# Attention by pairs of heads: scores with keys on partitions, row maxima in a pass of their own

**Trace summary.** One profiled execution on the slowest core, in us unless ns is written; L12 is line 12 of the kernel. 1 busy time (PEld: TensorE's weight loads), 2 busy tenths in 40 slices (PEclk: granted clock), 3 DMA queues, 4 the chain that ended last, 5 costly groups with the idle time before them and its releaser, 6 DMA issues.

```text
span 666.1 us, 13459 instructions
## 1 busy us (share of the span) xinstructions
PE 602.5 (90%) x3686; PEld 516.4 (78%) x3686; DVE 464.9 (70%) x1205; ACT 282.7 (42%) x721; POOL 337.7 (51%) x369
## 2 busy tenths in 40 slices
PE   4888998899989899999999999999999854999994
PEld 3767676667666699899899899899899743777673
DVE  3798989898989512258658648748748754579992
ACT  3676777676767521212211211211211225278651
POOL 6899899989998411112212212212213213268785
PEclk9899999999999999999999999999999985999998
DMA  6244444454444040110100110110111511997810
GB/s 183 79 139 145 148 126 142 139 153 121 147 128 129 19 153 1 51 44 2 64 32 2 57 39 0 47 48 0 38 58 44 241 63 27 339 368 287 328 37 23
DMA packets 31960, 69.77 MB, mean 105 GB/s; under 512 B 9069, under 2 KB 13293, under 8 KB 28736
## 3 DMA queue, kind: packets, MB, share of 16 engines
q1 hardware_dynamic: 30080, 67.04, 29.9%
q0 software_dynamic: 1856, 2.44, 1.2%
HBM read 59.80 MB, written 11.44 MB: 107 GB/s over the span
## 4 chain that ended last, share of the span: by engine, by line
PE 72%; POOL 10%; issue 6%; DVE 5%; DMA 2%; ACT 1%; POOLq 1%; SPq 1%; DVEq 1%; ACTq 0%
PE psS L1265 33%; PE psT L1306 7%; PE psT L1186 6%; PE psT L1345 6%; PE psS L1345 6%; POOL prob L523 4%; PE psS L1306 4%; POOL WL L528 4%; PE psO L1171 4%; PE psS L1151 2%; PE psS L1152 2%; POOL KH L510 1%; DVE WH L875 1%; PE psS L1340 1%; DVE PT L870 1%
## 5 line engine op out<-in xcount | busy, mean ns | idle before, releaser
L577 POOL TENSOR_TENSOR hL<-hmax,hH 128x384 fp32r<-128x384 f32 x36 | 43.8, 1216 | 210.6 <-ACT hH L749 210.6
L1265 PE MATMUL psS<-xsH,WH 128*128 128x384 f32 x432 | 146.2, 338 | 2.2 <-DVE xsL L919 2.0
L1265 PE MATMUL psS<-xsH,WL 128*128 128x384 f32 x432 | 145.1, 336 | 0.0
L1265 PE MATMUL psS<-xsL,WH 128*128 128x384 f32 x432 | 145.1, 336 | 0.0
L523 POOL TENSOR_SCALAR prob<-prob,rinv 128x576 f32<-128x576 f32 (+4 forms) x160 | 102.4, 654 | 21.0 <-DVE rinv L859 20.4
L928 DVE SCALAR_TENSOR_TENSOR dot_junk<-xo,w9b 128x512 bf16<-128x512 f32 x135 | 104.9, 832 | 0.0
L671 ACT ACTIVATE prob<-psS,nmax 128x576 f32<-128x576 f32 (+4 forms) x160 | 82.2, 527 | 44.5 <-DVE nmax L865 44.5
L1186 PE MATMUL psT<-ident,prob 128*128 128x128 f32 x480 | 77.5, 289 | 24.0 <-POOL prob L523 23.3
L1186 PEld LDWEIGHTS psT<-ident,prob 128*128 128x128 f32 x480 | 53.2, 144 | 49.8 <-DVE PT L870 25.1
L1265 PEld LDWEIGHTS psS<-xsH,WH 128*128 128x128 f32 x432 | 81.4, 188 | 3.0 <-issue 2.2
L1265 PEld LDWEIGHTS psS<-xsL,WH 128*128 128x128 f32 x432 | 81.5, 189 | 0.2
(11 more groups left out here) (163 smaller groups left out, 1073.9 us busy)
## 6 DMA issues: line engine op xcount, KB each, us to landing
raw<-wexp SPq DMA_DIRECT2D x24, 1024.0 KB, 5.9
kd<-kT SPq DMA_DIRECT2D x64, 144.0 KB, 2.9
qd<-qT SPq DMA_DIRECT2D x64, 144.0 KB, 2.9
wst<-wpack SPq DMA_DIRECT2D x16, 384.0 KB, 3.2
out<-xo SPq DMA_DIRECT2D x18, 256.0 KB, 2.1
x_rows<-xo SPq DMA_DIRECT2D x18, 256.0 KB, 2.3
vd<-v_main SPq DMA_DIRECT2D x32, 128.0 KB, 2.0
w9b<-w SPq DMA_DIRECT2D x1, 2304.0 KB, 9.0
```

The source lines that it names most:

```text
L1265: last = pe.matmul(psS[:, m, 0:TB], w_up(wb, m, kc, j), xb[:, kc, :], start=(kc == 0 and r == 0), stop=(kc == DC - 1 and r == 2))
```

**Old kernel.**

| | us |
|---|---|
| three timed runs | 666.0, 668.82, 669.03 |
| the profiled execution, its own time | 667.9 |
| its span in the profile | 666.1 |
| TensorE busy in the span | 602.5 |
| VectorE / ScalarE / GpSimd busy | 464.9 / 282.7 / 337.7 |
| granted TensorE clock, mean of the span | 0.976 of full speed |
| one pair of heads in the steady attention, from one start of scores to that of the second head after it (120.18 to 133.60) | 13.42 |

**Task.**

```python
# B, H, S, D = 4, 8, 576, 64; block = 64
scores = (1 / sqrt(D)) * (q @ k.transpose(0, 1, 3, 2))
scores = where(pos[:, None] // 64 >= pos[None, :] // 64, scores, -1e9)
scores = scores - scores.max(-1)
attn = exp(scores)
attn = attn / (attn.sum(-1) + 1e-9)
x = attn @ v                       # -> [2304, 512]
x = maximum(maximum(x @ w1, x @ w2), x @ w3) @ w_out
# then: a skip score, a gate over 8 experts, and for each kept token
# x + gate * relu(x @ w1[e]) @ w2[e] for its best expert e
```

**Change tried.** The attention now goes by pairs of heads, one head on partitions 0 to 63 and the other on 64 to 127.

- A pass of its own computes rough scores with queries on partitions, from the high parts alone, one matmul of contraction 64 per head and tile, for the row maxima. VectorE takes these, for both heads in one instruction. TensorE turns the 12 columns of maxima, VectorE copies them out, and two DMAs put them as rows into `SH`.
- The scores are computed again with keys on partitions, in four matmuls of contraction 64 per head and piece: high x high, high x low, low x high, and `sel` x `SH`, which subtracts the maxima and sets the mask. The two heads' matmuls alternate and write different PSUM banks.
- ScalarE's exp writes the probabilities with keys on partitions, with no transposes, no row sums, no copies out of PSUM, four instructions per pair.
- The product with v takes the probabilities as weights and v with a column of ones (65 columns) as the moving operand, so that the sums come in column 65. VectorE multiplies x by the reciprocal sums, TensorE turns x (5 transposes per pair), ScalarE copies it out.
- GpSimd splits q and `KL`; the pass over the probabilities is gone. q and k are loaded once and not twice.

```diff
--- before
+++ after
@@ -35,30 +35,34 @@
 QT = 5
-QS0 = [0] + [P * j - BLOCK for j in range(1, QT)]
-QW = [BLOCK] + [P] * (QT - 1)
 KEYS = [BLOCK + P * j for j in range(QT)]
-POFF = [P * j * (j + 1) // 2 for j in range(QT)]
-S_PARTS = {4: [(192, 0), (512, 320)], 3: [(1024, 0)], 2: [(1536, 0)], 1: [(0, 0)], 0: [(1856, 0)]}
-MIN_N = 192
-PCOLS = P * QT * (QT + 1) // 2
-GROUPS = [(4, 1), (3,), (2, 0)]
-TILE_ORDER = [j for g in GROUPS for j in g]
-GROUP_END = [2, 3, 5]
+NMX = QT + 1
+MAX_UNITS = [[(0, 4, 0, 512, 4)],
+             [(0, 4, 512, 576, 5), (64, 3, 0, 448, 3)],
+             [(0, 2, 0, 320, 2), (320, 1, 0, 192, 1)],
+             [(0, 0, 0, 64, 0)]]
+ST_UNITS = [[(0, 0, 0, 512)],
+            [(0, 0, 512, 576), (64, 1, 128, 576)],
+            [(0, 2, 256, 576), (320, 3, 384, 576)],
+            [(0, 4, 512, 576)]]
+NST = 4
+ST_COL = [0, 512, 1024, 1536]
+ST_LEN = [512, 512, 512, 64]
+KOFF = [0, 576, 1024, 1344, 1536]
+HCOLS = 1600
+VC = HD + 1
+QPAD = BLOCK + SEQ
+KPAD = QT * P
 XC = 192
-QCUT = 2 * XC
-UNITS = [(4, 0, 4), (4, 4, 1), (3, 0, 4), (2, 0, 3), (1, 0, 2), (0, 0, 1)]
-NU = len(UNITS)
-PV_JOBS = [[(0, 0, 0), (1, 384, 0), (1, 384, 1), (0, 64, 1), (1, 384, 2)],
-           [(1, 384, 3), (0, 192, 2), (1, 448, 4), (0, 320, 3)]]
-PV_LAST_KEY = [3, 4]
+XP = SEQ // XC
+VALUE_TILES = [(4, 2), (3, 1, 0)]
...
@@ -125,17 +129,22 @@
         a = ab.enter_context(ExitStack())
         qd = [sb(f"qd{t}", [P, SEQ], F32, a) for t in range(2)]
         kd = [sb(f"kd{t}", [P, SEQ], F32, a) for t in range(2)]
-        QS = [sb(f"QS{t}", [P, SEQ], F32R, a) for t in range(2)]
-        KH = [sb(f"KH{t}", [P, SEQ], F32R, a) for t in range(2)]
-        KL = [sb(f"KL{t}", [P, SEQ], F32R, a) for t in range(2)]
-        vd = [sb(f"vd{t}", [P, QT, HD], F32, a) for t in range(2)]
+        QH, QL, KH, KL = [], [], [], []
+        for t in range(2):
+            QH.append(sb(f"QH{t}", [P, QPAD], F32R, a))
+            QL.append(sb(f"QL{t}", [P, SEQ], F32R, a))
+            KH.append(sb(f"KH{t}", [P, KPAD], F32R, a))
+            KL.append(sb(f"KL{t}", [P, KPAD], F32R, a))
+        SH = [sb(f"SH{t}", [P, QPAD], F32R, a) for t in range(2)]
+        sel = sb("sel", [P, QT, P], F32R, a)
         wst = sb("wst", [P, WCOLS], F32, a)
-        prob = [sb(f"prob{t}", [P, PCOLS], F32, a) for t in range(2)]
-        PT = [sb(f"PT{t}", [P, QT, SEQ], F32, a) for t in range(2)]
-        nmax = [sb(f"nmax{t}", [P, QT], F32, a) for t in range(2)]
-        sums = [sb(f"sums{t}", [P, QT], F32, a) for t in range(2)]
-        sums_eps = [sb(f"sums_eps{t}", [P, QT], F32, a) for t in range(2)]
-        rinv = [sb(f"rinv{t}", [P, QT], F32, a) for t in range(2)]
+        vd = [sb(f"vd{t}", [P, 2 * QT, VC], F32, a) for t in range(2)]
+        xp = sb("xp", [P, QT, P], F32, a)
+        PT = [sb(f"PT{t}", [P, 2 * HCOLS + BLOCK], F32, a) for t in range(2)]
+        mx = sb("mx", [P, 2, NMX], F32, a)
+        nmS = sb("nmS", [16, P], F32R, a)
+        sums_eps = sb("sums_eps", [P, QT], F32, a)
+        rinv = sb("rinv", [P, QT], F32, a)
         a.close()
         b = ab.enter_context(ExitStack())
...
             def load_qk(n, t):
-                h = ds(n, 1)
-                for lo in (0, HD):
-                    sp.dma_start(kd[t][lo:lo + HD, :], kT[h].rearrange("o d s -> (o d) s")).then_inc(k_in[t], 16)
-                for lo in (0, HD):
-                    sp.dma_start(qd[t][lo:lo + HD, :], qT[h].rearrange("o d s -> (o d) s")).then_inc(q_in[t], 16)
+                sp.dma_start(kd[t][:], kT[ds(n, 1)].rearrange("o d s -> (o d) s")).then_inc(k_in[t], 16)
+                sp.dma_start(qd[t][:], qT[ds(n, 1)].rearrange("o d s -> (o d) s")).then_inc(q_in[t], 16)
...
+            def shift_rows(n, t):
+                sp.wait_ge(nm_done, n + 1)
+                for h in range(2):
+                    row = SH[t][h * HD:h * HD + 1, :].rearrange("o (j r) -> o j r", r=P)
+                    sp.dma_start(f32(row), f32(nmS[h * NMX:h * NMX + QT, :])).then_inc(sh_in[t], 16)
...
+            def pair(n, t, ahead=True, nxt=True, first=False):
+                if ahead:
+                    sp.wait_ge(q_hi, n + 2)
+                    sp.wait_ge(k_hi, n + 2)
+                    sp.wait_ge(q_lo, n + 2)
+                    sp.wait_ge(k_lo, n + 2)
+                    load_qk(n + 3, 1 - t)
+                if nxt:
+                    shift_rows(n + 1, 1 - t)
+                    if not first:
+                        sp.wait_ge(pv_done, 2 * n)
+                    load_v(n + 1, 1 - t)
+                    sp.wait_ge(w_split, n + 1)
+                    load_weights(n + 1)
...
+            def split_q_hi(n, t):
+                loaded = known(pool, 8 * (n - t) + 16)
+                before = known(pool, NST * n - NST)
                 pool.wait_ge(zeroed, NZERO)
...
+                pool.wait_ge(q_in[t], loaded)
                 if not (isinstance(n, int) and n < 2):
...
+            def split_lo(n, t):
+                done = known(pool, n + 1)
+                pool.wait_ge(zeroed, NZERO)
+                pool.wait_ge(q_hi, done)
+                pool.tensor_tensor(QL[t][:], qd[t][:], f32(QH[t][:, BLOCK:]), ALU.subtract).then_inc(q_lo, 1)
+                pool.wait_ge(k_hi, done)
+                pool.tensor_tensor(KL[t][:, 0:SEQ], kd[t][:], f32(KH[t][:, 0:SEQ]), ALU.subtract).then_inc(k_lo, 1)
+            def split_weights(u):
+                done = known(pool, u + 1)
+                pool.wait_ge(zeroed, NZERO)
+                pool.wait_ge(w_hi, done)
+                pool.tensor_tensor(WL[:, ds(u, 1), :].rearrange("p o n -> p (o n)"), wst[:],
+                                   f32(WH[:, ds(u, 1), :]).rearrange("p o n -> p (o n)"), ALU.subtract).then_inc(w_split, 1)
+            def pair(n, t, ahead=True):
+                split_weights(n)
+                if ahead:
+                    split_q_hi(n + 2, t)
+                    split_lo(n + 2, t)
...
+            def exps(n, t, u):
+                if u == 0 and not (isinstance(n, int) and n < 2):
+                    act.wait_ge(pv_done, 2 * n - 2)
+                act.wait_ge(st_done, NST * n + u + 1)
+                probs = PT[t][:, 0:2 * HCOLS].rearrange("p (h c) -> p h c", h=2)[:, :, ST_COL[u]:ST_COL[u] + ST_LEN[u]]
+                bank = 2 * (u % 2)
+                act.activation(probs, psS[:, bank:bank + 2, 0:ST_LEN[u]], ACT.Exp,
+                               scale=float(HD) ** -0.5).then_inc(exp_done, 1)
             def evacuate_x(n, p, t):
-                act.wait_ge(pv_done, n + 1)
-                piece = (p // DC) * (SEQ // XC)
-                for tile, q0, q1 in ((0, 0, QCUT), (1, QCUT, SEQ)):
-                    pieces = ds(piece + q0 // XC, (q1 - q0) // XC)
-                    done = act.activation(xT[t * HD:(t + 1) * HD, pieces, ds(p % DC, 1), :].rearrange("p a o n -> p (o a) n"),
-                                          psO[tile * HD:(tile + 1) * HD, t, 0:q1 - q0].rearrange("p (a n) -> p a n", n=XC),
-                                          ACT.Copy)
-                done.then_inc(xt_done, 1)
...
+            def pair(n, p, t, turn=True, ahead=True):
+                exps(n, t, 0)
+                if turn:
+                    evacuate_x(n - 2, p - 1, t)
+                exps(n, t, 1)
+                if ahead:
+                    split_k_hi(n + 2, t)
+                exps(n, t, 2)
+                exps(n, t, 3)
+            for t in range(2):
...
+            def maxima(n, t, u):
+                dve.wait_ge(m_done, NST * n + u + 1)
+                for col, j, k0, k1, place in MAX_UNITS[u]:
+                    last = dve.tensor_reduce(mx[:, :, place], psT[:, :, col:col + k1 - k0], AX.X, ALU.max, negate=True)
+                last.then_inc(max_done, 1)
+            def combine(n):
+                dve.wait_ge(max_done, NST * n + 2)
+                dve.tensor_tensor(mx[:, :, 4], mx[:, :, 4], mx[:, :, 5], ALU.min).then_inc(comb_done, 1)
+            def shift_out(n, t):
+                dve.wait_ge(nm_turned, n + 1)
+                if not (isinstance(n, int) and n == 0):
+                    dve.wait_ge(sh_in[1 - t], 16 * (n - 1 - (1 - t)) + 32)
+                dve.tensor_copy(nmS[0:2 * NMX, :], psT[0:2 * NMX, 0, P:2 * P]).then_inc(nm_done, 1)
+            def normalise(n, h):
+                dve.wait_ge(pv_done, 2 * n + h + 1)
+                if h == 0 and not (isinstance(n, int) and n == 0):
+                    dve.wait_ge(xtr_done, n)
+                view = psO[:, h, 0:QT * VC].rearrange("p (i c) -> p i c", c=VC)
+                dve.tensor_scalar(sums_eps[:], view[:, :, HD], EPS, None, ALU.add).then_inc(eps_done, 1)
+                dve.wait_ge(eps_done, 2 * n + h + 1)
+                dve.reciprocal(rinv[:], sums_eps[:]).then_inc(rinv_done, 1)
+                dve.wait_ge(rinv_done, 2 * n + h + 1)
+                dve.tensor_tensor(xp[:, :, head_half(h)], view[:, :, 0:HD], rinv[:].unsqueeze(2).to_broadcast([P, QT, HD]),
```

(206 more changed lines are left out.)

301 lines of the change are left out of this document (62 added, 239 removed).

**After the run.** New time over old: 1.178, so slower.

| | before | after |
|---|---|---|
| time, us | 668.88, median of 4 runs (666.0 to 669.03) | 793.24, median of 4 runs (787.17 to 810.24) |
| the profiled execution, its own time / its span | 667.9 / 666.1 | 787.17 / 785.4 |
| mean granted TensorE clock of the span | 0.976 | 0.859 |
| first matmul of the layer behind the attention starts at | 230.42 | 342.86 |
| a pair of heads in the steady attention | 13.42 | 14.72 to 25.3 |

The ratio is 1.178 (95% interval 1.173 to 1.184), from the two runs after that agree (787.17 and 787.46); two further runs, of 799 and 810 us, had a mean granted clock of 0.827 and 0.844. The other engines lost the work that they were to lose. Nearly all of the 119.3 us more in the span, 112.4 of them, arise before the first matmul of the next layer (342.86 - 230.42).

A forecast was written before the change was run, and what follows sets the result against it. TensorE was taken to set the time, 13.42 us a pair. Work of 10.6 us plus 0.6 and 0.9 gave 12.1; over 16 pairs 21 us gained, with a start some 4 us longer: 652 us, range 630 to 684.

The forecast's parts named there:

- The product with v: Attention, TensorE: 60 instructions of 65 columns a pair, at 0.065 to 0.075 us each, 4.2 us.
- the other side: Heads' matmuls don't overlap (3.3 us a pair more, near 700 us) or 60 weight loads cost 0.1 us each; slower 0.27.
- The rest of a full-clock pair: TensorE's work in a pair besides the product with v: scores 4.2 us, maxima and masks 1.5, transposes 0.7.
- The heads' half-height matmuls: Score pass on TensorE: the two heads' matmuls overlap, so their moves take half of 6.7 us a pair.
- Scores: Score matmuls on TensorE, with small pieces and loads: 4.2 us a pair.
- maxima and masks: TensorE's matmuls for row maxima and masks: 1.5 us a pair.
- transposes: The transposes left on TensorE after the change: 0.7 us a pair.
- changing between full and half array: TensorE's switches between full and half array: 0.6 us a pair on top of the 10.6.
- The new wait: Maxima go through transpose, copy and small DMA (about 2 us) before the next pair's first fourth score matmul: 0.9 us a pair.
- The start: Start of the attention: longer by some 4 us, since maxima, DMA and constants precede the first exp.
- The relief of the other engines: VectorE, ScalarE and GpSimd lose the probability passes, need under 8 us a pair and stop binding.

**Why the prediction was wrong.**

The forecast was 652 us (630 to 684), faster by 16.8; measured were 793.24 us, slower by 124. Main cause: the granted TensorE clock stood at half for most of the attention. In the changed kernel a pair of heads took 14.7 us at full clock and 25.3 us at half, and with useless matmuls put into TensorE's two idle spots (0.42 and 0.55 us a pair), nothing else changed, the clock held and the span went from 785.4 to 703.9 us. That is 81.5 us of the 119.3 us lost in the span. The other 38 us are, by an estimate from the traces, 21 us of full-clock pairs (14.75 us for 13.42, 16 times), 3 us of a later first matmul, 9 us of first pairs at half clock, and 7 us behind the start of the next layer (442.5 us for 435.7), where more of the last pair's work now stands.

Waits of TensorE in the kernel before, and busy times around two falls of its clock (the columns are stretch, length, busy us and instructions of TensorE matmuls, weight loads, VectorE, ScalarE and GpSimd, granted clock, DMA share, GB/s):

```profile
130.94 0.76 PE L1186 MATMUL psT<-ident,prob 128*128 128x128 f32 x5 [1.30 <-POOL prob L523]
...
230.42 0.41 PE L1265 MATMUL psS<-xsH,WH 128*128 128x384 f32 x1 [2.02 <-DVE xsL L919]
```

```profile
20.00:22.00 2.00, 0.37 (x2) 0.14 (x1) 1.90 (x6) 1.47 (x6) 1.12 (x2) 1.00 0.14 54
24.00:26.00 2.00, 2.00 (x11) 1.54 (x10) 1.44 (x3) 0.38 (x1) 1.92 (x3) 0.50 0.64 199
230.00:234.00 4.00, 3.58 (x12) 3.19 (x12) 1.67 (x4) 0.92 (x3) 0.00 (x0) 0.63 0.00 0
```

Step by step:

- **The clock was not in the sum.** Every price was taken from rows at full clock (2.4 GHz), and the forecast multiplied by 16 pairs as if it would last. In its steady attention the kernel before stood idle 1.30 us in one wait per pair and kept its clock (1.00 granted over 150 us). But its trace does show two falls, behind the 2.02 us wait before the next layer's first matmul and behind 2 us with TensorE busy for 0.37, so the risk could have been seen. The changed kernel stood idle for only 0.42 and 0.55 us at the turn and lost it. With the float32 product the runs show that it took both, idle spots and short moves: with 128 columns moved per weight load in place of 65, the clock held in nearly all pairs in spite of 1.05 us idle (702.7 us); with 65 columns it held when the work was reordered so that TensorE hardly waited (693.1 us), and when one idle spot was closed (698.9 us). With the product cut to one bf16 pass in the reordered kernel it kept changing between its levels, but there TensorE waited again, 2.8 us in a pair, so this doesn't tell the two apart. What exactly the chip counts was not measured.
- **The product with v was mis-sized: 4.2 us a pair forecast, 7.03 measured.** The forecast took 0.065 to 0.075 us for each of 60 instructions, by their 65 columns. Measured were 0.117 us, and the same 0.117 us with 128 columns: between 65 and 128 columns it is not the move that sets the price but what comes with each float32 weight load of 128 x 128. The rows before had this price: a float32 transpose, also one 128 x 128 load each, cost 0.103 us. The forecast named that as a way to the other side and weighed it too low. With 7.03 in place of 4.2 its own sum gives 652 + 16 x 2.83 = 697 us, over its range, and the reordered kernel, at full clock in nearly the whole attention, took 693.1. The "near 700 us" that it gave for the other side was worked out for heads whose matmuls don't overlap; they did overlap, so that this number came near is luck. The Trainium skill has the price of the load too, in TensorE: Matmul & The Clock Gate, "LDWEIGHTS (loading the stationary operand)": its columns / 1.2 give 107 ns for 128 columns, an estimate by that page. Its section "Weight-path perf modes" leaves float32 out of the fast load, and the traces agree: with bf16 probabilities a load of 128 x 128 and a move of 65 columns took 0.045 us together, with float32 ones 0.117. For float32r no run decides it: two loads of the score pass fitted into 0.11 us, but these are of half height and may run side by side.
- **The rest of a full-clock pair was right.** The heads' half-height matmuls overlapped: two 512-column matmuls in 0.23 us. Scores took 4.0 us (forecast 4.2), maxima and masks 1.6 (1.5), transposes 1.0 (0.7). With the idle spots closed by another order, the parts are 7.03 + 4.01 + 1.57 + 0.99 = 13.60 us, for 13.42 before. With 4.2 in place of 7.03 that would be 10.8 us, as forecast (10.6). The 0.6 us put on changing between full and half array did not show.
- **The new wait was right in size, half right in kind.** 0.9 us a pair were put on the rows of maxima; 0.42 us were these, 0.55 us were VectorE normalising x after the next maxima. The price of 0.97 us a pair at full clock is near the forecast; that it would also cost the clock was not seen.
- **The start was undersized.** The first matmul came at 10.79 us, for 7.45 before, which is near the 4 us forecast. But matmuls had half-clock durations up to nearly 60 us, where the kernel before had full-clock ones first at 19 us and for good from 26 us. In the reordered kernel two pairs took 18.15 and 17.65 us and not 13.60, 8.6 us more.
- **The relief of the other engines was real, and TensorE's own work ate it.** VectorE's busy time for a pair fell from 12.0 to 7.0 us and GpSimd's from 12.4 (138.11 of 150 us) to 5.2, and the wait of 1.30 us for GpSimd went. But TensorE's busy time for a pair went from 13.42 x 0.90 = 12.1 us to 13.6 us, more than the wait had cost.

What reordering gives back: with the same work in another order, 693.09 us (692.68 to 693.55), still 3.5% over the kernel before. Turning the product round so that v is the weight took TensorE's 13.6 us to 12.0 us a pair, but needed the reciprocal over 576 columns a head, 3.9 us of VectorE for each, and ended at 733 us; with the reciprocal left out, 674.4 us. The product in one bf16 pass, its low parts left out, took 663.95 us. No version that computes the whole result beat the kernel before.

**What to carry to other kernels.**

Price a matmul by the larger of its move and its weight load, with a row of the same weight type and size: here an instruction with a float32 128 x 128 load cost 0.10 to 0.12 us with 65 columns as with 128, so moving fewer columns saved nothing. Fewer loads with more columns behind each are a way out, worth about 0.8 us of the product's 7.0 here, if the layout that comes with them doesn't cost another engine more. Before trusting full-clock prices, ask where TensorE will stand still and how thin the work beside that is; when a slice of the clock falls to half, fill or close the idle spots in one experiment before looking for other causes; that alone brought back 81.5 us here. An order of work that lets one engine run a short, waited-for job before a long one can be worth far more than its own half microsecond: putting the normalisation before the next maxima, and nothing else, took 787.2 us to 698.9 us in the traced runs.

**What was unexpected in the hardware.**

- Adding work made the kernel faster: 14 bf16 matmuls a pair that nobody reads took the span from 785.4 to 703.9 us, and doubling the columns of the product, with its query tiles regrouped, took it to 700.6 us.
- A reciprocal on VectorE costs 6.7 ns a column (2.56 us for 384), where a multiplication or a maximum costs 1.2 to 1.4 ns (0.55 us for 384, 1.23 us for 1,024). On 5 columns (0.19 us) this does not show. The Trainium skill, VectorE: DVE Perf Modes, "First, the fixed hardware budget", says that it is iterated with a repeat count of 8, without a price; the trace shows 4.7 times the multiplication's time on 384 columns.
- The granted clock in the busy times by stretch is 1.00 in the first 50 us of the changed kernel, while its matmuls have half-clock durations (the distance for a 512-column pair was 0.43 us at 20 us, 0.23 us later). Here durations, not that column, told the clock before its first change.
